# Packed attention product: four heads in one full-width matmul instead of four 32-column matmuls

### What is the reference?

```python
# q, k, v: (4, 8, 576, 64)   p: (4, 8, 32, 64)   fp32
def sm_attn(qq, kk, vv):
    s = scale * np.matmul(qq, kk.transpose(0, 1, 3, 2))
    s = s - np.max(s, axis=-1, keepdims=True)
    a = np.exp(s)
    a = a / (np.sum(a, axis=-1, keepdims=True) + 1e-09)
    return np.matmul(a, vv)
p_packed = sm_attn(p, k, v)
out = sm_attn(q, p_packed, p_packed)
# then: out as (2304, 512) -> experts with Sinkhorn gates -> MLP with s * relu(h)**2 + b
```

### What does the change do?

The product of a quad and a chunk is one matmul with all 128 weight columns (four heads' packed queries) against 256 moving columns (four heads' `v`), written to 128 partitions x 256 columns of PSUM. Only the four diagonal blocks of 32 x 64 are wanted; the normalisation reads all 256 columns, and its multiplication by `blockmask` makes the other blocks zero. Before, it read 64 columns, broadcast over the four heads.

```diff
@@ normalise1 (VectorE)
                 for Q in range(QUADS):
                     nc.vector.scalar_tensor_tensor(
-                        out=pp[i][:, Q * 4 * D:(Q + 1) * 4 * D].rearrange("p (h d) -> p h d", h=4),
-                        in0=bank(PPB)[:, Q * D:(Q + 1) * D].unsqueeze(1).to_broadcast([P, 4, D]),
-                        scalar=stat[i][:, 8 + Q:9 + Q], in1=blockmask[:],
+                        out=pp[i][:, Q * 4 * D:(Q + 1) * 4 * D], in0=bank(PPB)[:, Q * 4 * D:(Q + 1) * 4 * D],
+                        scalar=stat[i][:, 8 + Q:9 + Q], in1=blockmask[:].rearrange("p h d -> p (h d)"),
                         op0=ALU.mult, op1=ALU.mult).then_inc(pp_ready, 1)
@@ packed (TensorE)
                 for Q in range(QUADS):
                     for c, (_, rows) in enumerate(CHUNKS):
-                        for hq in range(4):
-                            h = 4 * Q + hq
-                            if c < CH:
-                                vv = main[:].rearrange("p (h c d) -> p h c d", h=H, c=CH)[:, h, c, :]
-                            else:
-                                vv = tail[:, h * D:(h + 1) * D]
-                            last = mm(bank(PPB)[hq * NPACK:(hq + 1) * NPACK, Q * D:(Q + 1) * D],
-                                      e1T[i][0:rows, c, h * NPACK:(h + 1) * NPACK], vv, c == 0, c == CH)
+                        if c < CH:
+                            vv = main[:].rearrange("p (h c d) -> p h c d", h=H, c=CH)[:, Q * 4:Q * 4 + 4, c, :]
+                        else:
+                            vv = tail[:, Q * 4 * D:(Q + 1) * 4 * D]
+                        last = mm(bank(PPB)[:, Q * 4 * D:(Q + 1) * 4 * D], e1T[i][0:rows, c, Q * P:(Q + 1) * P], vv,
+                                  c == 0, c == CH)
                 last.then_inc(pp_full, 1)
```

### What did one profiled run look like?

The page is one execution under the profiler, slowest core; times in us unless marked ns, Lnnn a source line. Parts: engine busy times, 40 slices in busy tenths (PEclk is TensorE's granted clock), DMA queues, the critical chain, the costliest instruction groups (busy, mean ns, idle before and its releaser), DMA issues.

```text
span 1780.1 us, 26764 instructions
## 1 busy us (share of the span) xinstructions
PE 1753.5 (99%) x9861; PEld 1519.3 (85%) x9861; DVE 932.5 (52%) x1441; ACT 724.0 (41%) x1606; POOL 625.9 (35%) x400
## 2 busy tenths in 40 slices
PE   7899999999999999999999999999999999999999
PEld 5688888888898889888888988898888888888887
DVE  5755654444544444554455445544546555555555
ACT  4564446444345434544443444345443222222222
POOL 1264444434534444344444434434431001111100
PEclk9999999999999999999999999999999999999999
DMA  9811112111111211111121111111100000000002
GB/s 211 175 48 36 36 45 51 36 48 35 36 36 35 59 35 47 35 35 35 35 49 45 35 47 35 35 35 38 44 24 24 13 25 24 24 24 24 0 0 106
DMA packets 97294, 78.50 MB, mean 44 GB/s; under 512 B 43744, under 2 KB 84704, under 8 KB 97248
## 3 DMA queue, kind: packets, MB, share of 16 engines
q1 hardware_dynamic: 97248, 77.89, 18.1%
HBM read 73.16 MB, written 4.72 MB: 44 GB/s over the span
## 4 chain that ended last, share of the span: by engine, by line
PE 95%; DVE 3%; ACT 1%; SPq 1%; DMA 0%; issue 0%; DVEq 0%
PE PS L1121 94%; PE PS L1139 1%; SPq L361 1%; DVE acc L977 1%; PE PS L1377 0%; DMA k_raw<-k_dram 0%; DVE gate L954 0%; ACT first_raw L546 0%; DVE a_parts L857 0%; ACT a_parts L546 0%; DVE stat L808 0%; DVE stat L833 0%; DVE gate L940 0%; DVE pp L822 0%; SPq L364 0%
## 5 line engine op out<-in xcount | busy, mean ns | idle before, releaser
L1121 PE MATMUL PS<-w_hi,h_hi 128*128 128x512 f32 x1440 | 563.7, 391 | 1.5 <-DVE acc L977 1.5
L1121 PE MATMUL PS<-w_lo,h_hi 128*128 128x512 f32 x1440 | 562.4, 391 | 0.0
L1121 PE MATMUL PS<-w_hi,h_lo 128*128 128x512 f32 x1440 | 562.0, 390 | 0.0
L982 DVE SCALAR_TENSOR_TENSOR acc<-PS,gate,acc 128x512 f32<-128x512 f32 x504 | 378.0, 750 | 267.1 <-PE PS L1121 267.1
L683 ACT ACTIVATE h_hi<-PS 128x576 fp32r<-128x576 f32 x256 | 167.1, 653 | 674.9 <-PE PS L1121 674.2
L1121 PE MATMUL PS<-a_parts,g_parts 128*128 128x288 f32 x3072 | 437.7, 295 | 0.8 <-DVE h_lo L963 0.6
L1121 PEld LDWEIGHTS PS<-a_parts,g_parts 128*128 128x128 f32 x3072 | 417.9, 188 | 6.1 <-DVE h_lo L963 1.1
L546 ACT ACTIVATE g_raw<-PS 32x256 f32<-32x256 f32 x992 | 373.2, 376 | 14.2 <-PE PS L1121 0.3
L963 DVE SCALAR_TENSOR_TENSOR h_lo<-PS,h_hi 128x576 fp32r<-128x576 f32 x256 | 194.0, 758 | 327.6 <-ACT h_hi L683 327.6
L1121 PEld LDWEIGHTS PS<-w_hi,h_hi 128*128 128x128 f32 x1440 | 270.3, 188 | 60.9 <-DVE acc L977 4.0
L1121 PEld LDWEIGHTS PS<-w_hi,h_lo 128*128 128x128 f32 x1440 | 270.3, 188 | 57.8
(11 more groups left out here) (129 smaller groups left out, 1111.1 us busy)
## 6 DMA issues: line engine op xcount, KB each, us to landing
stage<-moe_w_dram SPq DMA_DIRECT2D x96, 512.0 KB, 5.0
out_dram<-acc SPq DMA_DIRECT2D x18, 256.0 KB, 2.0
k_raw<-k_dram SPq DMA_DIRECT2D x16, 256.0 KB, 6.0
q_raw<-q_dram SPq DMA_DIRECT2D x16, 256.0 KB, 5.6
v_raw<-v_dram SPq DMA_DIRECT2D x4, 1024.0 KB, 6.4
stage<-moe_w_in_dram SPq DMA_DIRECT2D x16, 256.0 KB, 2.8
stage<-moe_w_out_dram SPq DMA_DIRECT2D x8, 512.0 KB, 3.4
k_tail<-k_dram SPq DMA_DIRECT2D x4, 128.0 KB, 5.0
```

What stands on the lines that cost most here:

```text
L982: return nc.vector.scalar_tensor_tensor(out=dst, in0=y, scalar=share, in1=dst, op0=ALU.mult, op1=ALU.add)
L1121: return nc.tensor.matmul(dst, lhsT, rhs, start=start, stop=stop)
```

### How long did it take before?

| | |
|---|---|
| median of 3 runs | 1781.98 us (1781.37 to 1782.02) |
| profiled execution: time, span | 1782.02 us, 1780.1 us |
| TensorE busy | 1753.5 us, 99% |
| VectorE / ScalarE / GpSimd busy | 932.5 / 724.0 / 625.9 us |
| TensorE's share of the chain that ended last | 95% |
| mean granted clock | 0.999 |

### Faster or slower?

Change in run time: +0.66%.

| | before | after |
|---|---|---|
| median | 1782.0 us | 1793.82 us (1793.07 to 1794.22, 4 runs) |
| profiled execution: time, span | 1782.02, 1780.1 us | 1793.78, 1792.0 us |
| TensorE busy | 1753.5 us | 1767.6 us |
| TensorE matmul records | 9861 | 9621 |
| mean granted clock | 0.999 | 1.000 |

The ratio is 1.0066, 95% interval 1.0052 to 1.0082: 11.8 us slower, with 240 matmul records fewer.

A forecast was written before the change was run, and what follows sets the result against it. Attention was taken as bound by a latency chain, with a saturated TensorE behind it. Three batches add 8.1 us and the last about 1.1, sum 9.2; forecast 1791.0 us, range 1786.5 to 1794.5, chance of slower 0.92.

The forecast's parts named there:

- The records of the four heads overlap, and merging them takes that away: Packed product, exponentials times v: 80 overlapping records of about 0.22 us take 1.70 us; 20 full-width records can't overlap.
- A column of an fp32 record costs 0.89 ns, a 256-column record 0.22 us: TensorE stream time, from records of 64 to 512 moving columns growing from 220 to 618 ns.
- 1.70 us become 4.4, plus 2.7 us a batch: Packed product per batch: 20 records of 0.22 us give 4.4 us in place of 1.70.
- All of it on the chain in three batches: Attention batches 0 to 2: the whole longer product lies on the latency chain, 3 x 2.7 = 8.1 us.
- In the last batch 1.50 us of idle time hide a part: Last batch: TensorE sat idle 1.50 us after the product for ScalarE's copies, so only about 1.1 us shows.
- VectorE's part stays at 0.88 us: Normalisation after the product: VectorE's two operations keep 256 elements each and stay at 0.88 us together.
- The way out, full-width records that advance every 0.14 us: Strongest not-slower case: product 2.8 us, 3.3 us on top, none in last batch, 1785.3 us; chance of same 0.06.
- Nothing is given back later: After attention: what follows is a saturated TensorE, which gives back none of the added time.

### Why was the prediction right, and which term was too small?

Here "the product" is the time from the first matmul record of the packed product of a batch to the next transpose.

The main cause: each of the 20 rounds of a batch (2 quads, 5 chunks, 2 records for an fp32 matmul) now streams 256 moving columns, in one record across the whole array, where it used to stream 64, in four records side by side in four column groups (32 columns of the array each). With the long moving side alone, and weights of 32 columns as before, the kernel took 10.6 us more than the one before, and its product took 4.86 us in place of 1.66. The change took 11.8 us more, with a product of 5.00 us.

- *The records of the four heads overlap, and merging them takes that away.* Right. 80 records of 0.22 us took 1.66 us. The Trainium skill says the same in "TensorE: Matmul & The Clock Gate", Part 3 (packing small matmuls): outputs at PSUM partitions 0, 32, 64 and 96 put matmuls in separate column groups, which run concurrently. The traces agree, at 64 moving columns and at 256, where 80 records of 0.38 us took 4.86 us. That last run also shows that the lost overlap is not a price of its own: with the overlap kept, 256 columns cost nearly the same, so what costs is the length of the moving side.
- *A column of an fp32 record costs 0.89 ns, a 256-column record 0.22 us.* Right to some per cent: from 64 to 256 columns the runs give 0.83 ns, and main records of one shape follow one another after 0.216 us (seven steps from 47.64 to 49.15 us).
- *1.70 us become 4.4, plus 2.7 us a batch.* This was the mis-sized term: the chain of the kernel after shows 4.92 to 5.16 us, plus 3.2 to 3.5. The old figure was measured from first to last and had 0.6 us in it beside the stream, at least in part for the changes between 128-row and 64-row weights; the new one was twenty times the bare stream. Differences need both sides counted alike: 192 more columns in 20 rounds at 0.83 ns are 3.2 us, and the fixed part stays; full width adds the last 0.14 us. With the two tail chunks (those of 64 rows) side by side the product lost 0.29 us for two changes fewer, so part of the fixed time does lie there. "TensorEngine Tiling (Array Packing)" of the Trainium skill (Tiling Modes, Key Properties) states that a change of tiling mode drains TensorE. Whether 64 rows after 128 are such a change it doesn't say; the traces fit it as far as weight loads pause 0.33 us at each change, but don't show that the array runs empty.
- *All of it on the chain in three batches.* Right but for 0.6 us: three products 3.34 us longer are 10.0, and from the first product to the fourth 9.4 us came on top (8.1 were forecast by the smaller term). From the third product to the fourth it was 2.9 us, 20.23 us before and 23.15 after; no run isolates what took up the rest.
- *In the last batch 1.50 us of idle time hide a part.* Right: the product there is 3.4 us longer, less 1.5 is 1.9, and 1.7 us showed (1.1 were forecast). Changed there alone, the kernel lost the idle time and was 1.71 us longer on that stretch.
- *VectorE's part stays at 0.88 us.* Right: 0.88 us, contiguous or broadcast.
- *The way out, full-width records that advance every 0.14 us.* This didn't happen with 256 columns. With full-width weights and 64 moving columns a record came every 0.12 us, so a pace set by the width of the weights exists, but the stream of 0.216 us hides it. The 0.14 was a little high besides: it was busy time by records, and in a busy time the last record of each group stands whole.
- *Nothing is given back later.* Nothing speaks against it: the 1680 us of experts and MLP changed by 0.3 us. In the eight profiles, of all kernels, that stretch lies between 1679.2 and 1681.6 us, so less than about 2 us given back wouldn't show.

The forecast's sum, 1782.0 + 9.2, is 1791.2 us where it says 1791.0, which changes nothing. By the profiles 9.4 + 1.7 = 11.1 of the 11.9 us lie where the sum put them; 1.9 of the 2.7 us that it fell short come from the one term. What it doesn't hold: the first product also started 0.5 us later, after a stretch in which the two programs don't differ. In the eight profiles that start lies between 22.6 and 23.6 us without order by kernel, so it is put down to the single executions; no run isolates it.

### What carries over to other kernels?

Fewer and wider matmuls were no gain here, because the narrow ones already shared the array: count rounds times moving columns of one group, not records. A block-diagonal product computed densely multiplies the moving side by the number of blocks. When a measured stretch is replaced by an estimate, carry its fixed parts (here 0.6 us, in part for changes of weight shape) over to the new figure, or subtract them from the old.

### What did the runs show of the hardware that was not expected?

- At full width a change between 128-row and 64-row weights costs about 0.15 us: two fewer gave 0.29 us, and no weights were loaded for 0.33 us at each. With weights of 32 columns 0.59 us are left beside the stream, which would be four changes at the same price (an estimate; no run isolates it).
- Four column groups gave the full factor of four with long moving sides: 80 records of 32 weight columns and 256 moving ones took 4.86 us, 20 records of full width 5.00 us.
- Full-width fp32 weights with 64 moving columns came every 0.12 us, though each weight load is recorded with 0.19 us: so loads overlap in part with each other.
